# One 256-column projection for two heads, with a block-diagonal feature matrix, in an attention and mixture-of-experts kernel

**Profile.** How to read it: one execution, slowest core, us unless ns; L and a number is a source line. 1 busy time by engine, 2 the same in 40 slices (tenths; PEclk the granted TensorE clock), 3 DMA queues, 4 the chain that set the end, 5 groups by cost and what they waited for, 6 DMA issues and landing times.

```text
span 2125.5 us, 31899 instructions
## 1 busy us (share of the span) xinstructions
PE 2051.7 (97%) x12600; PEld 1225.6 (58%) x12600; DVE 1016.6 (48%) x1615; ACT 688.1 (32%) x1351; POOL 129.7 (6%) x162
## 2 busy tenths in 40 slices
PE   5999899999999999999999999999999998599998
PEld 4888755555555555555555555555555556477765
DVE  6899845544444444444444443444444424433443
ACT  3666423333333333323233332233333222122221
POOL 0122110000000000000000000000000000111110
PEclk9999899999999999999999999999999999699999
DMA  6333101122122112212211221221122222631600
GB/s 192 96 67 67 57 1 40 41 80 104 55 80 80 40 40 80 92 68 80 81 40 40 80 81 66 92 80 40 40 80 80 104 85 99 267 129 44 253 33 11
DMA packets 93093, 169.24 MB, mean 80 GB/s; under 512 B 60438, under 2 KB 60566, under 8 KB 89760
## 3 DMA queue, kind: packets, MB, share of 16 engines
q1 hardware_dynamic: 88960, 157.92, 21.1%
q0 software_dynamic: 4000, 9.45, 1.3%
HBM read 126.19 MB, written 44.83 MB: 80 GB/s over the span
## 4 chain that ended last, share of the span: by engine, by line
PE 93%; DVE 3%; DMA 3%; issue 1%; ACT 1%; POOL 0%; SPq 0%; DVEq 0%; POOLq 0%
PE ps L624 35%; PE ps L607 35%; PE ps L759 6%; PE ps L743 4%; PE ps L552 3%; PE ps L565 3%; DMA arena<-split_weights 3%; PE ps L745 2%; PE ps L531 2%; PE ps L540 1%; PE ps L518 1%; PE ps L644 1%; PE ps L716 0%; DVE vm L1061 0%; DVE fm L967 0%
## 5 line engine op out<-in xcount | busy, mean ns | idle before, releaser
L607 PE MATMUL ps<-arena 128*128 128x384 f16 x4608 | 773.8, 326 | 0.4 <-issue 0.4
L624 PE MATMUL ps<-arena 128*128 128x512 f16 x3456 | 771.1, 380 | 0.0
L607 PEld LDWEIGHTS ps<-arena 128*128 128x128 f16 x4608 | 451.2, 98 | 314.5 <-issue 2.3
L624 PEld LDWEIGHTS ps<-arena 128*128 128x128 f16 x3456 | 338.7, 98 | 393.2 <-issue 2.2
L859 ACT ACTIVATE arena<-ps 128x384 f32<-128x384 f32 x384 | 188.5, 491 | 1028.4 <-PE ps L607 1017.5
L1102 DVE TENSOR_TENSOR arena<-arena 128x384 f16<-128x384 f32 x384 | 214.1, 558 | 327.2 <-ACT arena L863 326.3
L1157 DVE SCALAR_TENSOR_TENSOR arena<-ps,wt,arena 128x512 f32<-128x512 f32 x126 | 94.6, 751 | 457.8 <-PE ps L624 457.8
L863 ACT ACTIVATE arena<-ps 128x384 f16<-128x384 f32 x384 | 186.0, 484 | 0.0
L1031 DVE SCALAR_TENSOR_TENSOR arena<-arena,wsc 128x1024 f16<-128x1024 f32 x128 | 164.2, 1285 | 6.9 <-ACT arena L828 6.9
L1015 DVE TENSOR_REDUCE wg<-arena 128x1 f32<-128x1024 f32 x128 | 154.5, 1211 | 19.8 <-DMA arena<-in_moe_w_dram 19.7
L828 ACT ACTIVATE arena<-arena,wsc 128x1024 f16<-128x1024 f32 x128 | 146.7, 1149 | 0.6 <-DVE wsc L958 0.5
(11 more groups left out here) (186 smaller groups left out, 1139.7 us busy)
## 6 DMA issues: line engine op xcount, KB each, us to landing
arena<-in_moe_w_dram SPq DMA_DIRECT2D x32, 2048.0 KB, 9.0
split_weights<-arena SPq DMA_DIRECT2D x16, 2048.0 KB, 7.4
arena<-split_weights SPq DMA_DIRECT2D x8, 4096.0 KB
arena<-in_q_dram SPq DMA_DIRECT2D x16, 288.0 KB, 3.4
arena<-in_k_dram SPq DMA_DIRECT2D x16, 288.0 KB, 3.9
arena<-in_v_dram SPq DMA_DIRECT2D x1, 4608.0 KB, 15.8
x_rows<-arena SPq DMA_DIRECT2D x18, 256.0 KB, 3.1
arena<-in_v_dram SPq DMA_DIRECT2D x32, 128.0 KB, 2.3
```

The source lines that it names most:

```text
L607: last = pe.matmul(o, ring[:, slot, sw, FF * c + 128 * j:FF * c + 128 * j + 128], xT[:, sx, c, BLK * blk:BLK * blk + BLK], start=(n == 0), ...
L624: last = pe.matmul(ps[:, Y_PS + tt, :], hbuf[:, blk % 2, sh, f, 128 * tt:128 * tt + 128], ring[:, slot, 2 + sw, D * f:D * f + D], start=(n ...
```

**Timings so far.**

- median of 3 runs: 2127.25 us (2126.93 to 2135.87)
- the profiled execution, its own time: 2127.25 us
- its span in the trace: 2125.5 us
- PE busy: 2051.7 us (97%)
- PEld (weight loads) busy: 1225.6 us (58%)
- DVE busy: 1016.6 us (48%)
- ACT busy: 688.1 us (32%)
- POOL busy: 129.7 us (6%)
- mean granted TensorE clock: 0.982

**Task.**

```python
def phi(x):                                   # x is q or k: (4, 8, 576, 64)
    proj = np.einsum('bhsd,df->bhsf', x, w_phi)          # w_phi: (64, 128)
    proj = proj - np.max(np.abs(proj), axis=-1, keepdims=True)
    return np.concatenate([np.exp(proj), np.exp(-proj)], axis=-1)
q_p, k_p = (phi(q), phi(k))
kv = np.einsum('bhsf,bhsd->bhfd', k_p, v)
z = np.sum(k_p, axis=2)
num = np.einsum('bhsf,bhfd->bhsd', q_p, kv)
den = np.einsum('bhsf,bhf->bhs', q_p, z)[..., None] + 1e-06
x = num / den                                 # then a dense and a routed expert layer
```

**Modification.** The two copies of w_phi (128 columns each) become the two diagonal blocks of one 128 x 256 matrix whose other half POOL sets to zero. A tile is projected by one matmul with all 128 rows and 256 columns where two matmuls with 64 rows and 128 columns stood. The result lies in PSUM as 768 columns in a row, by tile and then by q and k, and `z` has the same order. The first DMAs wait for the memset of the matrix. On DVE `side` (`stationary` or `numerators`) now stands before `invert`, and `invert` takes a third of the columns (192) in each group where it took 384, 96 and 96. The values of the semaphore `consts` rise by one.

```diff
--- before.py
+++ after.py
@@ -110,7 +110,7 @@
         qk = take(2 * RT * 128).rearrange("p (u t s d) -> p u t s d", u=2, s=2, t=RT)
         vone = take(2 * (RT + 1) * (DH + 1)).rearrange("p (u t c) -> p u t c", u=2, t=RT + 1)
         qkT = take(2 * GT * 128).rearrange("p (u n) -> p u n", u=2)
-        z = take(2 * GT * 256).rearrange("p (u s t f) -> p u s t f", u=2, s=2, t=GT)
+        z = take(2 * GT * 256).rearrange("p (u t s f) -> p u t s f", u=2, t=GT, s=2)
         kp = take(2 * 2 * RT * 128).rearrange("p (u s t f) -> p u s t f", u=2, s=2, t=RT)
         qpT = take(2 * 2 * RT * 128).rearrange("p (u s n) -> p u s n", u=2, s=2)
         kvst = take(2 * 2 * 128).rearrange("p (x s c) -> p x s c", x=2, s=2)
@@ -139,7 +139,7 @@
         upper = sb("upper", [128, 128], f32)
         iota = sb("iota", [128, 128], f32)
         tokid1 = sb("tokid1", [128, NT], f32)
-        wphi = sb("wphi", [128, F], f32)
+        wphi = sb("wphi", [128, 2 * F], f32)
         gate_raw = sb("gate_raw", [128, KC, E], f32)
         gate_w = sb("gate_w", [128, 2, KC, E], f16)
         eps = sb("eps", [128, 1], f32)
@@ -171,7 +171,7 @@
         ps = ctx.enter_context(nc.psum_tensor("ps", [128, 8, 512], f32))
 
         T_PS = ps[:, 0, 0:GT * 128]
-        PJ_PS = ps[:, 1:3, 0:GT * 128].rearrange("p s (t f) -> p s t f", t=GT)
+        PJ_PS = ps[:, 1:3, :].rearrange("p a n -> p (a n)")[:, 0:GT * 256]
         ZT_PS = ps[:, 3, 0:GT * 128]
         KV_PS = ps[:, 4, 0:4 * (DH + 1)].rearrange("p (x s c) -> p x s c", x=2, s=2)
         NUM = ((5, 0, S // 2), (6, S // 2, S))
@@ -267,7 +267,6 @@
             return [(n, "A", e + 1, 0), (n + 1, "A", e + 1, 1), (n + 2, "B", e, 0), (n + 3, "B", e, 1)]
 
         PIECES = ((), (0, 1), (2, 3))
-        RECIP = (0, 4 * S // 6, 5 * S // 6, S)
         SPAN = SLOTS // 4
         SK0 = 4
         EARLY = NT - BT
@@ -303,8 +302,9 @@
 
         @block.sync
         def _(sp):
-            sp.dma_start(wphi[0:64, :], w_phi).then_inc(small_in, 16)
-            sp.dma_start(wphi[64:128, :], w_phi).then_inc(small_in, 16)
+            sp.wait_ge(consts, 1)
+            sp.dma_start(wphi[0:64, 0:F], w_phi).then_inc(small_in, 16)
+            sp.dma_start(wphi[64:128, F:2 * F], w_phi).then_inc(small_in, 16)
 
             def load_qk(i, u):
                 sp.dma_start(qk[:, u, :, 0, :], q_v[i]).then_inc(qk_in[u], 16)
@@ -329,7 +329,7 @@
             sp.dma_start(tau_sb[:, :], tau.partition_broadcast(128)).then_inc(small_in, 16)
             load_qk(1, 1)
             sp.dma_start(vall, vall_v).then_inc(vall_in, 16)
-            sp.wait_ge(consts, 1)
+            sp.wait_ge(consts, 2)
             load_v(0, 0)
             load_v(1, 1)
             load_raw(0, w1a_v[0])
@@ -402,6 +402,7 @@
                 ins.then_inc(consts, 1)
                 pool.wait_ge(consts, n_k[0])
 
+            const(pool.memset(wphi[:, :], 0.0))
             c(pool.memset(vone.rearrange("p u t c -> p (u t c)"), 0.0))
             c(pool.memset(vone[:, :, 0:MID, DH:DH + 1], 1.0))
             c(pool.memset(vone[:, :, MID + 2:RT + 1, DH:DH + 1], 1.0))
@@ -505,7 +506,7 @@
 
         @block.tensor
         def _(pe):
-            pe.wait_ge(consts, 2)
+            pe.wait_ge(consts, 3)
 
             def turn(c, par, g):
 
@@ -526,10 +527,8 @@
                 if due(u):
                     pe.wait_ge(z_ready, u)
                 for t in range(GT):
-                    for s in range(2):
-                        rows = slice(64 * s, 64 * s + 64)
-                        last = pe.matmul(PJ_PS[:, s, t, :], qkT[rows, up, 128 * t:128 * t + 128], wphi[rows, :],
-                                         start=True, stop=True)
+                    last = pe.matmul(PJ_PS[:, 256 * t:256 * t + 256], qkT[:, up, 128 * t:128 * t + 128],
+                                     wphi[:, :], start=True, stop=True)
                 last.then_inc(proj_done, 1)
 
             def turn_z(u, up):
@@ -537,7 +536,7 @@
                 if due(u):
                     pe.wait_ge(qexp_done, u)
                 for t in range(GT):
-                    last = pe.transpose(ZT_PS[:, 128 * t:128 * t + 128], z[:, up, 0, t, :], ident[:, :])
+                    last = pe.transpose(ZT_PS[:, 128 * t:128 * t + 128], z[:, up, t, 0, :], ident[:, :])
                 last.then_inc(zt_done, 1)
 
             def keys_values(i, par):
@@ -694,7 +693,7 @@
             row_steps(EARLY, NT)
 
 
-            pe.wait_ge(consts, 4)
+            pe.wait_ge(consts, 5)
             pe.wait_ge(rt_prefix, 1)
             pe.matmul(ps[:, 0, 0:NT * E], upper[:, :], R[:, 3, :], start=True, stop=True)
             pe.matmul(ps[:, 1, 0:NT * E], ones[:, :], R[:, 3, :], start=True, stop=True).then_inc(rt_prefix, 1)
@@ -789,8 +788,8 @@
                 if g == 0:
                     if due(i - 1):
                         act.wait_ge(kv_done, i - 1)
-                act.activation(kp[:, par, 0, GT * g:GT * g + GT, :], z[:, up, 1, :, :], ACT.Exp)
-                act.activation(kp[:, par, 1, GT * g:GT * g + GT, :], z[:, up, 1, :, :], ACT.Exp, scale=-1.0)\
+                act.activation(kp[:, par, 0, GT * g:GT * g + GT, :], z[:, up, :, 1, :], ACT.Exp)
+                act.activation(kp[:, par, 1, GT * g:GT * g + GT, :], z[:, up, :, 1, :], ACT.Exp, scale=-1.0)\
                    .then_inc(kexp_done, 1)
 
             def query_exps(u, g, i, par):
@@ -963,14 +962,15 @@
             def features(u, up):
 
                 dve.wait_ge(proj_done, u + 1)
-                fs = fm[:, up, :].rearrange("p (s t) -> p s t", s=2)
-                dve.tensor_reduce(fs, PJ_PS, AX, ALU.max, apply_absolute_value=True).then_inc(amax_done, 1)
+                pj = PJ_PS.rearrange("p (a f) -> p a f", f=F)
+                dve.tensor_reduce(fm[:, up, :], pj, AX, ALU.max, apply_absolute_value=True).then_inc(amax_done, 1)
                 dve.wait_ge(amax_done, u + 1)
                 if due(u - 1):
                     dve.wait_ge(kexp_done, u - 1)
                 if due(u - 1):
                     dve.wait_ge(zt_done, u - 1)
-                dve.tensor_tensor(z[:, up, :, :, :], PJ_PS, fs.unsqueeze(3).broadcast_to([128, 2, GT, F]), ALU.subtract)\
+                zf = z[:, up, :, :, :].rearrange("p t s f -> p (t s) f")
+                dve.tensor_tensor(zf, pj, fm[:, up, :].unsqueeze(2).broadcast_to([128, 2 * GT, F]), ALU.subtract)\
                    .then_inc(z_ready, 1)
 
             def stationary(i):
@@ -997,7 +997,7 @@
 
                 if g == 0:
                     dve.wait_ge(den_ready, 2 * i + 2)
-                cols = slice(RECIP[g], RECIP[g + 1])
+                cols = slice(S // GP * g, S // GP * (g + 1))
                 dve.reciprocal(den[:, u, cols], den[:, u, cols]).then_inc(recip_done, 1)
 
             def side(g, prev, par):
@@ -1037,10 +1037,10 @@
                         features(u, up)
                         if first and par == 0 and g == GP - 1:
                             scales()
+                        if prev is not None:
+                            side(g, prev, 1 - par)
                         if not first:
                             invert(2 * c + par - 2, g, par)
-                        if prev is not None:
-                            side(g, prev, 1 - par)
 
                         if last and par == 0 and g == GP - 1:
                             for k in range(WP):
@@ -1089,8 +1089,8 @@
 
             pairs(dve, attention)
             for g in range(GP):
+                side(g, PAIRS - 1, 1)
                 invert(PAIRS - 2, g, 0)
-                side(g, PAIRS - 1, 1)
             for g in range(GP):
                 invert(PAIRS - 1, g, 1)
             dve.scalar_tensor_tensor(out=ce[:, 0:1], in0=winv[:, 0:1], scalar=winv[:, 1:2], in1=xsc[:, 2:3],
@@ -1241,7 +1241,7 @@
             rl(dve.tensor_reduce(mx, lg, AX, ALU.max))
             dve.tensor_tensor(d, lg, over_e(mx), ALU.subtract).then_inc(rt_exp, 1)
 
-            dve.wait_ge(consts, 4)
+            dve.wait_ge(consts, 5)
             i8 = iota[:, 0:E]
             rl(dve.tensor_tensor(v8(R[:, 4, :]), lg, over_e(mx), ALU.is_equal))
             rl(dve.tensor_scalar(re[:, 0, :], i8, float(E), None, ALU.subtract))
@@ -1299,7 +1299,7 @@
             def over_s(a_):
                 return a_.unsqueeze(2).broadcast_to([128, NT, MT])
 
-            dve.wait_ge(consts, 5)
+            dve.wait_ge(consts, 6)
             rl(dve.tensor_tensor(sels[:, :, 2, :], iota[:, 0:MT].unsqueeze(1).broadcast_to([128, NT, MT]),
                                  over_s(rs[:, 10, :]), ALU.is_equal))
             rl(dve.tensor_tensor(sels[:, :, 0, :], sels[:, :, 2, :], over_s(tokid1[:, :]), ALU.mult))
```

**Forecast.** The prediction took TensorE to bound the attention stage from about 53 to 231 us. It summed 2127 + 19 (pairs) + 4 (start) + 1 (tail) = 2151, less a little for the clock: 2150 us, range 2139 to 2156 us.

**Outcome.** The kernel now needs 1.1% more time.

| | before | after |
|---|---|---|
| median | 2131.40 us (4 runs, 2126.93 to 2135.87) | 2153.02 us (4 runs, 2148.77 to 2161.63) |
| ratio of the times, with its 95% interval | | 1.0109 (1.0072 to 1.0147) |
| span of the profiled execution | 2125.5 us | 2155.7 us |
| PE busy | 2051.7 us | 2070.4 us |
| DVE busy | 1016.6 us | 1014.6 us |

The kernel is 1.1% slower. Fewer instructions (31330 against 31899) and no more work on DVE did not help.

A forecast was written before the change was run, and what follows sets the result against it.

The forecast's parts named there:

- the start: Start of attention: projection on the path, about +1 us for each of three groups, +0.5 us for loads awaiting memset; +4 us.
- TensorE is the limit in the steady pairs: Attention stage, about 53 to 231 us: TensorE limits and waits for nobody, busy all 53.00 us from 159 to 212.
- The wide projection costs +0.49 us a group, +1.5 us a pair, +19 us: Attention pairs: six 256-column matmuls need about 1.36 us against 0.87; +19 us over some 13 pairs.
- The reordered reciprocals change little where DVE has slack: DVE in attention: the reordered reciprocals change little where it has slack; only the tail was given a cost, about +1 us.
- The tail costs about +1 us: Attention's tail: the 2.54 us reciprocal runs while TensorE does keys and values; moving it behind costs about +1 us.
- the clock may win some back: From 212 to 266 us, granted clock 0.84: a fuller TensorE may win back a few us.
- The other side: Projection: narrow matmuls limited by weight loads, six wide ones say 0.7 us, kernel near 2119 us; no separate chance given.

**Why the prediction was right in its sum and wrong in its parts.**

The forecast was 2150 us from 2127, a ratio of 1.0107; the median measured is 2153.02 us from 2131.40, a ratio of 1.0109. That it came out so closely is luck. Of the 24.6 us by which the attention stage grew in the traces, the wide projection holds about 11 where the forecast had 19, the start 2 where it had 4, and the new order on VectorE about 12 where it had 1: one term too large by about as much as another was too small.

**The main cause.** The larger of two causes is the order on VectorE, where the reciprocal moved behind the stationary or numerators step. That order alone (with the equal thirds, and the narrow projection kept) made the kernel 1.11% slower (2157.53 us against 2136.64), as much as the whole change with its 1.09%; the wide projection alone made it 0.46% slower (2144.82 us). A pair of heads took 13.32 us before, 14.20 with the wide projection alone, 14.51 with the order alone and 14.85 with both. So the costs do not add, because the longer projection hides a part of the wait that the order brings. Counted behind the wide projection, the order costs 12 x 0.65 us in the steady pairs and 4.5 us in the tail, about 12, and the projection 12 x 0.88, about 11. Counted the other way round, the order costs 1.19 us a pair and the projection only 0.34 more.

**TensorE is the limit in the steady pairs: right.** It was busy for all of the 159.83 us of twelve pairs before, and with the wide projection alone for all of 170.45.

**The wide projection costs +0.49 us a group, +1.5 us a pair, +19 us: right in its mechanism, too large in its size.** Multiplying by the zeros is not free, because two 64-row matmuls on different halves ran at the same time, and one matmul on all 128 rows leaves no room for another. In the kernel before the twelve narrow instructions start two at a time. With its two loops swapped, so that most neighbours lie on the same half, the same matmuls took 1.20 us for 0.87. The projection itself went from 0.87 to 1.30 or 1.35 us, near the 1.36 forecast. But the sum took the neighbours as fixed, and they got 0.15 us a group cheaper, probably since TensorE no longer changes between 64 and 128 rows. That leaves 0.29 us a group, 0.88 us a pair and 10.6 us in twelve pairs, a little over half of the 19 us forecast for 13.

**The reordered reciprocals change little where DVE has slack: wrong.** This is the step that failed. DVE was 91% busy in these stretches (144.92 of 159.83 us), and its slack lay behind its work, not in front of the instruction that TensorE waits for. DVE works in program order and waits 2.12 us for the keys-and-values matmuls that the stationary step reads. In front of that step the reciprocal fell into the time before this wait; behind it, its 1.34 us delay the reduction on the next projection: the reduction starts 2.49 us after the projection in the kernel after and 1.55 us with the old order. Of those 0.94 us TensorE's queries cover about a third, and the rest shows in front of the second projection, which starts 2.52 us after the queries in place of 1.94. The next projection itself takes 0.07 us longer, which makes 0.65 us a pair. The old order ran the longest reciprocal, 2.54 us, while TensorE was in keys and values. With the old order but three equal reciprocals the steady pair stayed at 14.20 us, so with the wide projection it is the order that makes the wait.

**The tail costs about +1 us and the clock may win some back: too small, and the clock the wrong way round.** The tail, from the fifteenth keys-and-values step to the first gate matmul, took 50.06 us in place of 45.56. It took 50.02 us with the VectorE order alone, and 45.20 and 45.81 us in the two kernels with a wide projection and the old order. Against 45.20 us, three waits of TensorE make up 3.5 of the 4.9 us: 2.47 and 4.83 us for DVE's subtraction in place of 1.31 and 3.61, and 1.79 us for POOL in place of 0.63 in front of the gate matmuls. With the VectorE order alone they are 2.75, 5.09 and 1.80 us. The rest is the clock. Behind the first of these waits the wide projection took 2.90 us at a granted clock of 0.50 in both kernels, against 1.51 us of full speed, but the transposes and queries behind it took 4.1 us at 0.62 in the kernel after and 2.9 us at 0.90 with the old order. Over the tail the granted clock was 0.76 in the kernel after and 0.81 before, so nothing was won back. The Trainium skill, "TensorE: Matmul & The Clock Gate", says that idle time brings the clock down to its lower level; the trace agrees. The clock can lengthen a tail by itself as well: with the old order and the loops swapped, where the waits are 1.22, 3.56 and 0.63 us, the tail took 48.52 us, 27.5 us of it at a granted clock of 0.66. So of the 4.5 us, 3.5 are the order's, and the last one is not settled.

**The start costs +4 us: not settled.** The third keys-and-values step came 1.8 us later in the kernel after, 4.0 us later with the wide projection alone and 7.2 us later with the wide projection, the old order and equal thirds; but also 6.2 us later with narrow matmuls in swapped loops, and 0.5 us sooner with the VectorE order alone. TensorE's speed changes at another moment in each execution there: the first keys-and-values step took 8.63 us in the trace before and 4.58 us in the trace after. (The profile gives the projections of the start, 1.65 us each before, a granted clock of 1.00; that they ran at half clock is read from their time alone.) One trace of each kernel does not say what the change costs here.

**The other side, six wide matmuls at 0.7 us because the narrow ones do not overlap: refuted.** Six wide ones took 1.30 to 1.35 us, and the narrow ones start two at a time.

**What to carry to other kernels.**

Two matmuls with half of the rows, on different row halves and next to each other in program order, are about as cheap as one with all rows and half of the columns (a pair of 128-column instructions every 0.11 us here; by the queries' 0.254 us for 288 columns, 128 columns on all rows are estimated at 0.11 us too). Before merging them into one block-diagonal matmul, count its columns. When an engine off the critical path is 90% busy, as DVE was here, do not ask for its slack but for the latency from its input to the instruction that the limiting engine waits for, and put long work that nobody waits for where the limiting engine is in a long step of its own. And when a change has two parts, a total that fits the forecast confirms neither: time the parts alone.

**What the runs showed of the hardware.**

- Swapping two loops over the same six matmuls, with the halves of the rows no longer in turn, cost 0.33 us a group and 0.6% of the kernel.
- Two f32 instructions of 64 rows and 128 columns on different row halves start together, and the next start comes about 0.11 us later, as late as behind a single one. A whole projection gains less than that factor of two, 0.87 us against 1.30 to 1.35 for the wide one, since the first step takes 0.21 us all the same.
- With 64-row matmuls between them, the 128-row queries and transposes took about 0.15 us a group more than without.
- A cost of two parts need not be their sum: 0.88 and 1.19 us a pair alone, 1.53 us together.
